# Scores two steps ahead of the turned probabilities in the lone stretch of an attention kernel

### Which function is being tuned?

```python
scores = scale * np.matmul(q, k.transpose(0, 1, 3, 2)) + bias
scores = np.where(keep, scores, -1000000000.0)
a = np.exp(scores - np.max(scores, axis=-1, keepdims=True))
a = a / (np.sum(a, axis=-1, keepdims=True) + 1e-09)
x = np.matmul(a, v)                                  # then (B, S, 512)
xn = (x - mu) / np.sqrt(var + 1e-06) * g_ln
x = x + np.maximum(xn @ w_ch1, 0.0) @ w_ch2          # 512 -> 2048 -> 512
h = np.maximum(x.transpose(0, 2, 1) @ w_tok1, 0.0) @ w_tok2
u = x + h.transpose(0, 2, 1)
out = u + np.maximum(u @ w_ch1b, 0.0) @ w_ch2b       # 512 -> 1536 -> 512
```

### Which lines change?

The scores run two steps ahead of the turned probabilities in the lone stretch, in three PSUM banks and three buffers of probabilities (one is a piece of `x` not yet in use); the row sums have three buffers. The turned probabilities keep one bank, so each turn waits for the copy of the turn before. The scores, the bias and the exponentials of step `ALONE + 1` move into the last lone step.

```diff
         def s_bank(g):
-            return 0 if g < ALONE and g % 2 == 0 else S_BANK
-
-        def t_bank(g):
-            return 1 if g < ALONE and g % 2 == 0 else T_BANK
+            return (0, S_BANK, 1)[g % 3] if g < ALONE + 2 else S_BANK
+
+        def probs_of(g):
+
+            if g <= ALONE and g % 3 == 2:
+                return x[:, TT - CT - 1, :].rearrange("p (a c) -> p a c", a=2)
+            return probs[:, g % 3 if g <= ALONE else g % 2]
...
-                last = g - 2 if g < ALONE else g - 1
+                last = g - 3 if g < ALONE + 2 else g - 1
...
                 pe.wait_ge(probs_ready, g + 1)
-                if g >= 2:
-
-                    pe.wait_ge(probsT_ready, g - 1)
+                if g >= 1:
+
+                    pe.wait_ge(probsT_ready, g)
...
             scores(0)
+            scores(1)
             for g in range(ALONE):
-                scores(g + 1)
+                scores(g + 2)
...
             turn_probs(ALONE)
-            scores(ALONE + 1)
             hidden1(0)
...
             exponents(0)
+            exponents(1)
             units = iter(range(AHEAD, UNITS1 + UNITS_TOK + UNITS2))
             for g in range(ALONE):
                 copy_turned(g)
-                exponents(g + 1)
+                exponents(g + 2)
...
-                if 2 <= g < ALONE + 3:
+                if 3 <= g <= ALONE:
+
+                    dve.wait_ge(probs_turned, g - 2)
+                elif ALONE < g < ALONE + 3:
 
                     dve.wait_ge(probs_turned, g - 1)
...
             add_bias(0)
+            add_bias(1)
             for g in range(ALONE):
-                add_bias(g + 1)
+                add_bias(g + 2)
...
                     extra(g - 1)
-                    add_bias(g + 1)
```

More of the change, by code:

```diff
@@ L84, in build @@
         neg_max = sb("neg_max", [P, 4, 2])
-        sums = sb("sums", [P, 2, H])
+        sums = sb("sums", [P, 3, H])
         recip = sb("recip", [P, 2, H])
@@ L728, in turn_probs @@
                     for j in range(2 - m, 2):
-                        mm = pe.transpose(ps[:, t_bank(g), (2 * a + j) * P:(2 * a + j + 1) * P],
-                                          probs[:, g % 2, a, j * P:(j + 1) * P], ident[:])
+                        mm = pe.transpose(ps[:, T_BANK, (2 * a + j) * P:(2 * a + j + 1) * P],
+                                          probs_of(g)[:, a, j * P:(j + 1) * P], ident[:])
                 mm.then_inc(probs_turned, 1)
@@ L843, in outward1 @@
                 for t in tiles:
+                    if r == 0 and t == 1:
+                        pe.wait_ge(biased, ALONE + 2)
                     if f == 0 and c > 0:
@@ L1032, in exponents @@
                 for a in range(2):
-                    y = probs[:, g % 2, a, W - w:W]
+                    y = probs_of(g)[:, a, W - w:W]
                     h = 2 * (g % PAIRS) + a
                     e = nc.scalar.activation(y, y, ACT.Exp, bias=neg_max[:, g % 4, a:a + 1], scale=-1.0,
-                                             accum_out=sums[:, n % 2, h:h + 1])
+                                             accum_out=sums[:, n % 3, h:h + 1])
                 e.then_inc(probs_ready, 1)
@@ L1045, in copy_turned @@
                 nc.scalar.copy(probsT[:, g % 2, kept, :],
-                               ps[:, t_bank(g), :].rearrange("p (n q) -> p n q", n=4)[:, kept, :]
+                               ps[:, T_BANK, :].rearrange("p (n q) -> p n q", n=4)[:, kept, :]
                                ).then_inc(probsT_ready, 1)
@@ L1272, in add_bias @@
                 dve.wait_ge(scores_ready, g + 1)
-                if 2 <= g < ALONE + 3:
+                if 3 <= g <= ALONE:
+                    dve.wait_ge(probs_turned, g - 2)
+                elif ALONE < g < ALONE + 3:
                     dve.wait_ge(probs_turned, g - 1)
-                elif g >= 2:
+                elif g >= 3:
                     dve.wait_ge(probsT_ready, g // 2 * 2)
@@ L1285, in add_bias @@
                     h = 2 * (g % PAIRS) + a
-                    r = V.tensor_tensor_reduce(probs[:, g % 2, a, W - w:W], ps[:, s_bank(g), a * w:(a + 1) * w],
+                    r = V.tensor_tensor_reduce(probs_of(g)[:, a, W - w:W], ps[:, s_bank(g), a * w:(a + 1) * w],
                                                (pen0 if first else pen)[:, h, :], -1.0 / D ** 0.5, HUGE, ALU.add, ALU.min,
@@ L1351, in finish_tile @@
                 dve.wait_ge(pv_done, PAIRS * (n + 1))
-                V.tensor_scalar(recip[:, n % 2, :], sums[:, n % 2, :], 1e-9, None, ALU.add).then_inc(sums_guarded, 1)
+                V.tensor_scalar(recip[:, n % 2, :], sums[:, n % 3, :], 1e-9, None, ALU.add).then_inc(sums_guarded, 1)
                 dve.wait_ge(sums_guarded, n + 1)
```

### What does the profiler show before the change?

How to read it: one execution, slowest core, us unless ns; L and a number is a source line. 1 busy time by engine, 2 the same in 40 slices (tenths; PEclk the granted TensorE clock), 3 DMA queues, 4 the chain that set the end, 5 groups by cost and what they waited for, 6 DMA issues and landing times.

```text
span 611.8 us, 8533 instructions
## 1 busy us (share of the span) xinstructions
PE 597.5 (98%) x2994; PEld 505.2 (83%) x2994; DVE 291.9 (48%) x701; ACT 243.8 (40%) x537; POOL 250.5 (41%) x246
## 2 busy tenths in 40 slices
PE   8799899999999999989999999999999999999997
PEld 7798788888888888878888887878888888888886
DVE  5589579667879896543221116561221212221112
ACT  3677585565657665424544346211111111111010
POOL 6545387667586776446666776100000000000000
PEclk9899999999999999999999999999999999999999
DMA  6654447475554532323454553000000100010001
GB/s 143 151 133 106 105 108 178 99 185 117 129 152 107 126 100 82 86 74 112 148 155 142 140 144 108 1 1 1 1 0 1 69 0 0 0 69 1 0 1 69
DMA packets 99163, 51.11 MB, mean 84 GB/s; under 512 B 53684, under 2 KB 89012, under 8 KB 99124
## 3 DMA queue, kind: packets, MB, share of 16 engines
q1 hardware_dynamic: 98080, 50.35, 31.7%
q10 hardware_dynamic: 1044, 0.26, 0.2%
HBM read 47.45 MB, written 6.29 MB: 88 GB/s over the span
## 4 chain that ended last, share of the span: by engine, by line
PE 90%; DVE 4%; ACT 2%; issue 2%; DMA 1%; POOL 1%; ACTq 0%; DVEq 0%
PE ps L653 27%; PE ps L655 26%; PE ps L654 26%; PE ps L751 4%; PE ps L716 2%; ACT probs L1035 1%; PE ps L729 1%; DMA k_raw<-in_k 1%; PE ps L884 1%; PE ps L675 1%; DVE probs L1286 1%; POOL w_lo_a L574 1%; DMA stage<-in_moe_w_ch 1%; ACT qT_hi L996 1%; PE ps L790 1%
## 5 line engine op out<-in xcount | busy, mean ns | idle before, releaser
L574 POOL TENSOR_TENSOR w_lo_a<-stage,w_hi_a 128x512 fp32r<-128x512 f32 x94 | 125.0, 1350 | 29.9 <-ACT w_hi_a L986 29.2
L653 PE MATMUL ps<-xT_hi,w_hi_a 128*128 128x512 f32 (+1 forms) x240 | 93.7, 391 | 2.8 <-DVE hT_lo L1400 1.7
L1512 DVE SCALAR_TENSOR_TENSOR hT_lo<-ps,hT_hi 128x512 fp32r<-128x512 f32 x36 | 24.9, 692 | 149.0 <-ACT hT_hi L1149 149.0
L655 PE MATMUL ps<-xT_hi,w_lo_a 128*128 128x512 f32 (+1 forms) x240 | 93.4, 389 | 0.0
L654 PE MATMUL ps<-xT_lo,w_hi_a 128*128 128x512 f32 (+1 forms) x240 | 93.4, 389 | 0.0
L653 PE MATMUL ps<-w_hi_a,hT_hi 128*128 128x512 f32 x232 | 92.9, 400 | 0.0
L655 PE MATMUL ps<-w_hi_a,hT_lo 128*128 128x512 f32 x232 | 90.6, 391 | 0.0
L654 PE MATMUL ps<-w_lo_a,hT_hi 128*128 128x512 f32 x232 | 90.6, 390 | 0.0
L1149 ACT ACTIVATE hT_hi<-ps 128x512 fp32r<-128x512 f32 x36 | 21.5, 598 | 170.3 <-PE ps L655 170.3
L1304 DVE STREAM_TRANSPOSE probsT<-probs 32x256 f32<-32x256 f32 (+1 forms) x212 | 70.5, 333 | 8.4 <-ACT probs L1035 5.6
L1035 ACT ACTIVATE probs<-probs,neg_max 128x256 f32<-128x256 f32 (+1 forms) x96 | 46.4, 485 | 38.3 <-DVE neg_max L1286 38.3
(11 more groups left out here) (132 smaller groups left out, 1000.9 us busy)
## 6 DMA issues: line engine op xcount, KB each, us to landing
stage<-in_moe_w_ch SPq DMA_DIRECT2D x120, 256.0 KB, 2.9
vt<-in_v SPq DMA_DIRECT2D x12, 256.0 KB, 3.4
q_blk<-q_laid SPq DMA_DIRECT2D x12, 256.0 KB, 4.0
out<-x SPq DMA_DIRECT2D x12, 256.0 KB, 2.1
q_raw<-in_q SPq DMA_DIRECT2D x6, 256.0 KB, 3.2
q_laid<-in_q SPq DMA_DIRECT2D x48, 32.0 KB, 2.6
k_laid<-in_k SPq DMA_DIRECT2D x48, 32.0 KB, 2.7
xc<-k_laid SPq DMA_DIRECT2D x12, 128.0 KB, 3.1
```

What stands on the lines that cost most here:

```text
L574: nc.gpsimd.tensor_tensor(w_lo(u), stage[:, u % 3, :], w_hi(u).bitcast(F32), ALU.subtract).then_inc(split, 1)
L653: pe.matmul(dst, a_hi, b_hi, start=first, stop=False)
L655: return pe.matmul(dst, a_lo, b_hi, start=False, stop=last)
L1512: V.scalar_tensor_tensor(hT_lo[:, f % 2, :], ps[:, H2_BANK + f % 2, :], 0.0, hT_hi[:, f % 2, :].bitcast(F32), ALU.max, ALU.subtract).then_ ...
```

### How fast was the old version?

| what | us |
|---|---|
| median of three runs | 612.72 |
| the profiled execution's own time | 613.63 |
| its span | 611.8 |
| TensorE matmul busy in the span | 597.5 (98%) |
| from 22.07 to 64.00 us: TensorE matmul busy | 39.54 of 41.93 |
| the same stretch: VectorE busy | 33.44 |
| the same stretch: ScalarE busy | 29.58 |

### What happened to the run time?

Change in run time: +1.7%.

With the change the kernel took 623.17 us (median of four runs, 621.05 to 623.46), the kernel before beside it 612.96 us (610.7 to 613.57): a ratio of 1.0172, 95% interval 1.0152 to 1.0192. It is 10.2 us slower. A ratio is the one on record for runs taken beside each other, and need not be the quotient of the two medians.

A forecast was written before the change was run, and what follows sets the result against it. TensorE was taken as nearly filled from about 36 us, so only its own gaps in the first 67 us could be won. Terms -2.7, +1.6, +1.4, +0.5 and +0.5 gave +1.3 us on 612.7: 614.0 us, range 611.3 to 616.8.

The forecast's parts named there:

- The exponentials no longer waited for: Lone stretch: the turn of the probabilities waits seven times for ScalarE's exponentials, 2.7 us together; most of that goes, -2.7 us.
- The single bank of turned probabilities costs little: Lone stretch: 1.64 us pass from a turn to the next scores, enough for the copy out of the bank.
- Gaps of 0.8 us at tiles 3 and 4: New tiles 3 and 4: VectorE needs about 2.5 us against TensorE's 1.64 us of work; +1.6 us in the sum.
- A gap of 2.4 us at tile 2: Tile 2: q's low half, 1.39 us, lies in the same step; perhaps 1 us replaces nearby slack, +1.4 us.
- 0.5 us more at tile 1: Tile 1: the 1.7 us wait for q stays, an earlier pair's turn and values now behind it; about +0.5 us.
- The first failed step: End of the lone stretch: VectorE does one more bias before centring the last tile, 0.8 us, partly hidden; +0.5 us.
- The second failed step: Tile boundaries of the lone stretch: TensorE's gaps were summed at their own length, with no term for a lower clock.
- The strongest way to the other side: Lone stretch: VectorE runs far enough ahead that tile boundaries cost nothing and all exponential waits go; 610.0 us.

### Why was the prediction wrong?

The prediction was 614.0 us, 1.3 us slower than before; it came out 10.2 us slower. The direction was right, and so was the cause at the tiles that it looked at; the size was not. It took one boundary for a small term, put the lower clock at nothing and counted one gain twice.

**The main cause.** The scores of a tile's first pair were issued one step earlier, but its q and k were still turned and split into halves in the old steps, so TensorE came to them too soon and stood 2.82, 2.82, 0.56, 1.06 and 3.21 us at tiles 1 to 5 (in the kernel before 1.65 us at tile 1, nothing at the others), and after the three long ones it worked at half its clock. With only these first pairs issued where they had been, and all else of the change kept, the kernel took 612.37 us, a ratio of 1.0008 to the kernel before.

**The exponentials no longer waited for: -2.7 us.** Right: TensorE's seven waits for them are gone from the trace.

**The single bank of turned probabilities costs little.** Right: no turn waits for the copy out of it in the changed kernel, and the kernel before with one bank instead of two took 611.48 us against 611.78.

**Gaps of 0.8 us at tiles 3 and 4,** from two halves of bias and two of k on VectorE against 1.64 us of work on TensorE. Right: 0.56 and 1.06 us, and at tile 3 VectorE does these four one behind the other from 44.37 to 46.47 us.

**A gap of 2.4 us at tile 2, of which 1 us replaces slack nearby, and 0.5 us more at tile 1.** The gap at tile 2 was 2.82 us. The slack nearby in the kernel before was two waits for exponentials, of 0.41 and 0.42 us (30.04 and 33.13 us), which the 2.7 us had already counted; so the term should have been the whole gap. At tile 1 the wait for q grew from 1.65 to 2.82 us, by 1.17 us, since TensorE arrived with less work in front of it.

**The first failed step: only tiles 1 to 4 were counted.** The prediction took step 20, whose scores moved into the lone stretch (the 19 steps of attention that run by themselves), for one more bias on VectorE, 0.8 us, partly hidden: +0.5 us. Step 20 is the first pair of tile 5, and so a fifth boundary, where VectorE has the centring of a finished tile ahead of the k halves. That was the longest wait, 3.21 us. With the scores of step 20 alone put back behind the lone stretch the kernel took 619.31 us, a ratio of 1.0098 instead of 1.0172, some 3 to 4.5 us less.

**The second failed step: waits were summed at their own length, and the lower clock behind them put at nothing.** Each long wait was followed by matmuls at half the pace: the granted clock was 0.58 from 20 to 28 us (before 0.79), 0.66 from 34 to 39 us (1.00) and 0.51 from 71 to 76 us (1.00). With the waits left in place but filled with products of the identity, so that the clock stayed at 1.00, the kernel took 617.74 us and its ratio fell from 1.0172 to 1.0070: 4 us by the medians, 6 by the ratios, was the clock. The kernel before already showed such a low stretch behind its 1.65 us wait, and the prediction did not use it.

**The sum, as the traces have it.** From the first scores to `hidden1(0)`, the start of the feed-forward layer, the time grew by 10.07 us: TensorE stood 5.33 us longer and was busy 4.74 us longer with the same work. The five waits come to 10.47 us, of which 1.65 were there before; the waits for exponentials, 2.7 us, and some smaller ones went. The 4.74 us go to the lower clock, but not all behind the waits: at the start of the stretch TensorE kept the pace of the low level to past 17 us, in the kernel before to 14.8 us, which by the distances of the starts is about 1.4 us (an estimate). That leaves some 3.3 us behind the waits. The kernel before lost about 1.5 us behind its own wait, estimated in the same way, and together they lie within the 4 to 6 us that the filling won back.

**The strongest way to the other side, 610.0 us,** with boundaries that cost nothing and no waits for exponentials. It did not come, and it did not come either with the first pairs back in their old steps: in that kernel, at 612.37 us, the waits for exponentials are gone, but VectorE is busy for 15.03 of the 16 us from 50 to 66 us and TensorE waits 1.9 us for its k halves there; at tile 1 it waits 2.40 us instead of 1.65, with a longer low clock behind it. The shares of the two were not measured.

Moving the turning and splitting of q and k one step earlier, along with the scores, was not tried.

### What carries over to other kernels?

When a stage is moved ahead in a software pipeline, go through everything it reads, at each boundary where it needs something new (a new tile, the step behind the last loop turn), and count the work that its producer has ahead of it in its own program order; what was not moved along becomes a wait there. Before adding a second step of lead, look at which engine ends the stretch: if it is not the one that gains the lead, the waits only change their names. On TensorE a wait of some microseconds is dearer than its length where the trace shows the granted clock falling behind it, so price it with the work that follows.

### What did the hardware show that was not expected?

- The low clock behind three waits of 2.82, 2.82 and 3.21 us was about half of the loss: filling the waits with useless products won back 4 to 6 us, though the first of the waits still ended at 21.60 us.
- One product of the identity with itself in 32-bit floats is two matmul instructions, 0.11 us each at the high clock: 44 instructions in 4.8 us for 22 products.
- At the start of the lone stretch the recorded granted clock is 1.00 in both kernels (9.5 to 18.2 us after the change), while the matmuls of the first scores start 0.21 us apart, the pace of the low level (10.62 and 10.83 us after the change); before the change the scores from 14.77 us on start 0.11 us apart. There the starts of the matmuls tell the clock better than its record does.
- When this slow pace ends differs from trace to trace: at 10.8 us in the kernel before with one bank of turned probabilities, whose scores of tile 1 then start at 18.86 us instead of 20.34 and whose profiled execution took 611.59 us instead of 613.63; at 14.8 us in the kernel before; past 17 us in all five traces with scores two steps ahead. One of these five, the one with each tile's first pair back in its old step, is as fast as the kernel before (612.37 us), so the slow start does not make the loss; but of the difference between the traces before and after the change it is some 1.4 us (an estimate), and whether the order of the scores prolongs it, no run settles.
